# One kernel for attention, an MLP and a routed expert layer: the stores of a unit's four output tiles no longer wait for each other

### Which function is being tuned?

```python
x = attention(q, k, v)                         # reshaped to 1536 tokens x 512
h = np.maximum(x @ w_in, 0.0)                  # 512 -> 2048
x = (h * h) @ w_out                            # 2048 -> 512
noisy = x @ w_gate + log1p(exp(x @ w_noise)) * noise
top2, top2_w = two best of 8 experts, softmax over the two
for e in range(8):
    for k in range(2):
        mask = top2[:, k] == e
        h = np.maximum(x[mask] @ w1[e], 0.0)   # 512 -> 1024
        out[mask] += top2_w[mask, k, None] * (h @ w2[e])
```

### What does the change do?

- POOL no longer waits for a store before it issues the next of the same unit. It waits for all stores of the unit before ahead of a unit's first store.
- The semaphore y_stored becomes two, one for each buffer of y_sb. ACT and DVE wait on these.
- Stores of one unit must then not touch the same row. DVE writes every row number of 1536 or more, and every shared row of tiles 1 and 3 in units 0 and 7, to a number of its own, 1536 + 128 t + partition (`spare`). In unit_meta three dependent instructions take the place of one. CAP grows from 1664 to 2048 rows; SP zeroes 16 blocks of out in place of 13.
- POOL makes the constants `spare` and `again` at the start: one memset, four iotas and two memsets more.
- POOL reads `over` ahead of unit 2, and not after the last store. The wait for the last stores moves to SP, behind its overflow loop.

```diff
-CAP = N_TOK + P
+CAP = N_TOK + 4 * P
...
-        own = mem.place("own", [P, UT], F32)
+        row_facts = mem.place("row_facts", [P, 4, UT], F32)
+        own, again, spare, tok_f = (row_facts[:, i, :] for i in range(4))
...
+            for i in range(2):
+                sp.wait_ge(y_stored[i], 16 * (UT // 2) * N_EXP)
...
             pool.memset(own[:, :], 1.0).then_inc(pool_steps, 1)
-            pool.wait_ge(pool_steps, 7)
+            pool.memset(again[:, :], 0.0).then_inc(pool_steps, 1)
+            pool.wait_ge(pool_steps, 8)
+            for t in range(UT):
+                pool.iota(spare[:, t:t + 1], [[0, 1]], base=t * P, channel_multiplier=1, allow_small_or_imprecise_dtypes=True)
+                if t in (1, 3):
+                    pool.memset(again[0:ROWS_OFF[t - 1] + P - ROWS_OFF[t], t:t + 1], float(N_TOK))
...
             for u in range(N_EXP):
+                if u == 2:
+                    pool.wait_ge(tables_ready, 1)
+                    over = pool.value_load(tables[0:1, T_ALL:T_ALL + 1], min_val=0, max_val=OVER)
+                if u > 0:
+                    pool.wait_ge(y_stored[0], 16 * (UT // 2) * u)
+                    pool.wait_ge(y_stored[1], 16 * (UT // 2) * u)
                 for t in range(UT):
-                    n = UT * u + t
-                    pool.wait_ge(e_y, n + 1)
+                    pool.wait_ge(e_y, UT * u + t + 1)
                     pool.wait_ge(e_meta, 4 * u + 2 * (t // 2) + 2)
-                    store(u, n, u % 2, t)
-                    pool.wait_ge(y_stored, 16 * (n + 1))
-            pool.wait_ge(tables_ready, 1)
-            over = pool.value_load(tables[0:1, T_ALL:T_ALL + 1], min_val=0, max_val=OVER)
+                    store(u, UT * u + t, u % 2, t)
...
-                    act.wait_ge(y_stored, 16 * (n - 1))
+                    act.wait_ge(y_stored[t % 2], 16 * (UT // 2) * u + 16 * (t // 2))
...
-                dve.tensor_copy(meta_tok[r, s, ts].unsqueeze(2), xg[r, ts, COL_TOK:COL_TOK + 1]).then_inc(e_meta, 1)
+                k, place = 2 * u + half, spare[r, ts]
+                tok, extra = tok_f[r, 0:2], tok_f[r, 2:4]
+                if not isinstance(k, int) or k > 0:
+                    dve.wait_ge(e_meta, 2 * k)
+                    carry(dve)
+                if is_wide(u):
+                    dve.tensor_copy(tok.unsqueeze(2), xg[r, ts, COL_TOK:COL_TOK + 1]).then_inc(meta_tok_step, 1)
+                else:
+                    dve.tensor_tensor(tok.unsqueeze(2), xg[r, ts, COL_TOK:COL_TOK + 1], again[r, ts].unsqueeze(2),
+                                      ALU.max).then_inc(meta_tok_step, 1)
+                dve.wait_ge(meta_tok_step, 2 * k + 1)
+                carry(dve)
+                dve.scalar_tensor_tensor(extra, tok, float(N_TOK), place, ALU.is_ge, ALU.mult).then_inc(meta_tok_step, 1)
+                dve.wait_ge(meta_tok_step, 2 * k + 2)
+                carry(dve)
+                dve.scalar_tensor_tensor(meta_tok[r, s, ts], tok, float(N_TOK), extra, ALU.min, ALU.add).then_inc(e_meta, 1)
...
-                            dve.wait_ge(y_stored, 16 * UT * u)
+                            dve.wait_ge(y_stored[0], 16 * (UT // 2) * u)
+                            dve.wait_ge(y_stored[1], 16 * (UT // 2) * u)
                             unit_meta(u + 1, (u + 1) % 2, u + 1, t // 2, 64 * (u + 2))
```

More of the change, by code:

```diff
@@ L246, in build @@
         e_l1, e_h_hi, e_h_lo = sem("e_l1"), sem("e_h_hi"), sem("e_h_lo")
-        e_l2, e_y, y_stored = sem("e_l2"), sem("e_y"), sem("y_stored")
+        meta_tok_step = sem("meta_tok_step")
+        e_l2, e_y, y_stored = sem("e_l2"), sem("e_y"), [sem("y_stored0"), sem("y_stored1")]
         e_yT, e_yrows = sem("e_yT"), sem("e_yrows")
@@ L523, in split @@
                 n_split[0] += 1
-                pool.wait_ge(pool_steps, 7 + n_split[0])
+                pool.wait_ge(pool_steps, 8 + n_split[0])
                 pool.tensor_tensor(piece(w_lo, s, i), piece(w_raw, s, i), piece(w_hi, s, i).bitcast(F32),
@@ L550, in store @@
                                         in_=y_sb[0:rows, n % 2, :], in_offset=None, compute_op=ALU.add,
-                                        bounds_check=CAP - 1).then_inc(y_stored, 16)
+                                        bounds_check=CAP - 1).then_inc(y_stored[n % 2], 16)
             pool.wait_ge(out_zeroed, 16 * (CAP // P))
             for u in range(N_EXP):
+                if u == 2:
[4 more added lines that the diff above has]
+                    pool.wait_ge(y_stored[1], 16 * (UT // 2) * u)
                 for t in range(UT):
-                    n = UT * u + t
-                    pool.wait_ge(e_y, n + 1)
+                    pool.wait_ge(e_y, UT * u + t + 1)
                     pool.wait_ge(e_meta, 4 * u + 2 * (t // 2) + 2)
-                    store(u, n, u % 2, t)
-                    pool.wait_ge(y_stored, 16 * (n + 1))
-            pool.wait_ge(tables_ready, 1)
-            over = pool.value_load(tables[0:1, T_ALL:T_ALL + 1], min_val=0, max_val=OVER)
+                    store(u, UT * u + t, u % 2, t)
             with pool.Fori(0, OVER) as j:
@@ L567, in _ @@
                         carry(pool)
+                        for i in range(2):
+                            pool.wait_ge(y_stored[i], 16 * (UT // 2) * j + 16 * ((UT * N_EXP + t + 1 - i) // 2))
+                            carry(pool)
                         store(j + N_EXP, t, 0, t)
-                        pool.wait_ge(y_stored, 16 * UT * j + 16 * (UT * N_EXP + t + 1))
+                    for i in range(2):
+                        pool.wait_ge(y_stored[i], 16 * (UT // 2) * j + 16 * (UT // 2) * (N_EXP + 1))
                         carry(pool)
@@ L734, in rows_result @@
                 act.wait_ge(e_meta, 4 * u + 2 * (t // 2) + 2)
-                act.wait_ge(y_stored, 16 * (n - 1))
+                act.wait_ge(y_stored[t % 2], 16 * (n // 2))
                 act.activation(y_sb[0:PART, t % 2, :], ps[0:PART, X_BANKS[t % 2], :], ACT.Copy,
@@ L1198, in _ @@
                         input_lo(u, t)
-                    dve.wait_ge(y_stored, 16 * UT * j + 16 * UT * N_EXP)
+                    dve.wait_ge(y_stored[0], 16 * (UT // 2) * j + 16 * (UT // 2) * N_EXP)
+                    dve.wait_ge(y_stored[1], 16 * (UT // 2) * j + 16 * (UT // 2) * N_EXP)
                     carry(dve)
```

### What does the profiler show before the change?

One profiled execution on the slowest core, in us unless ns is written; L12 is line 12 of the kernel. 1 busy time (PEld: TensorE's weight loads), 2 busy tenths in 40 slices (PEclk: granted clock), 3 DMA queues, 4 the chain that ended last, 5 costly groups with the idle time before them and its releaser, 6 DMA issues.

```text
span 764.6 us, 12376 instructions
## 1 busy us (share of the span) xinstructions
PE 712.1 (93%) x4940; PEld 629.0 (82%) x4940; DVE 316.2 (41%) x728; ACT 286.8 (38%) x557; POOL 113.7 (15%) x100
## 2 busy tenths in 40 slices
PE   5589997999999999999998699999999999999991
PEld 4478875888788887888878698999999999999980
DVE  5488872542222442224555117443434252525200
ACT  3446762432122321223344125344444344435310
POOL 5192000000000031000310402002120202020221
PEclk9888998999999999999999799999999999999996
DMA  7954628920000011001615424554555537371232
GB/s 236 328 171 137 215 73 289 385 94 1 0 1 1 2 63 51 0 0 44 245 70 220 155 60 117 177 200 99 144 168 150 155 90 221 95 224 23 28 46 29
DMA packets 39379, 91.89 MB, mean 120 GB/s; under 512 B 6680, under 2 KB 6680, under 8 KB 39320
## 3 DMA queue, kind: packets, MB, share of 16 engines
q1 hardware_dynamic: 32792, 77.43, 29.6%
q0 software_dynamic: 6528, 13.66, 9.0%
HBM read 67.03 MB, written 24.03 MB: 119 GB/s over the span
## 4 chain that ended last, share of the span: by engine, by line
PE 84%; DVE 5%; DMA 4%; ACT 3%; issue 1%; POOL 1%; SPq 0%; DVEq 0%; ACTq 0%; POOLq 0%
PE ps L1419 19%; PE ps L1342 18%; PE ps L1332 17%; PE ps L1450 14%; PE ps L1434 5%; PE ps L1225 2%; PE ps L1407 2%; PE ps L1257 2%; DMA k_sb<-kT 2%; ACT s_probs L592 2%; DVE s_inv L848 1%; PE ps L1462 1%; PE ps L1238 1%; PE ps L1239 1%; PE ps L1359 1%
## 5 line engine op out<-in xcount | busy, mean ns | idle before, releaser
L1120 DVE SCALAR_TENSOR_TENSOR hT_lo<-ps,hT_hi 128x416 fp32r<-128x416 f32 (+2 forms) x64 | 37.1, 590 | 134.7 <-ACT hT_hi L709 132.5
L1068 DVE TENSOR_TENSOR w_lo<-w_raw,w_hi 128x2048 fp32r<-128x2048 f32 x36 | 82.5, 2291 | 22.2 <-ACT w_hi L671 22.2
L549 POOL DMA_INDIRECT out<-y_sb,meta_tok x32 | 51.6, 1614 | 268.4 <-ACT y_sb L736 188.3
L952 DVE SCALAR_TENSOR_TENSOR g_sb<-ps,g_sb 128x512 f32<-128x512 f32 x48 | 33.2, 692 | 119.3 <-ACT g_sb L637 118.1
L637 ACT ACTIVATE g_sb<-ps 128x512 f32<-128x512 f32 x48 | 28.7, 598 | 143.2 <-PE ps L1332 141.5
L537 POOL DMA_INDIRECT expert_rows<-x_rows,slots_i x24 | 26.9, 1119 | 343.7 <-DVE slots_i L1058 337.3
L1342 PE MATMUL ps<-w_hi,gT_hi 128*128 128x512 f32 x192 | 76.6, 399 | 0.6 <-DVE gT_lo L954 0.5
L1342 PE MATMUL ps<-w_lo,gT_hi 128*128 128x512 f32 x192 | 75.9, 395 | 0.0
L1342 PE MATMUL ps<-w_hi,gT_lo 128*128 128x512 f32 x192 | 75.7, 394 | 0.0
L1450 PE MATMUL ps<-hT_hi,w_hi 128*128 128x416 f32 x192 | 69.6, 363 | 0.0
L671 ACT ACTIVATE w_hi<-w_raw 128x2048 fp32r<-128x2048 f32 x36 | 69.1, 1919 | 0.0
(11 more groups left out here) (173 smaller groups left out, 1247.7 us busy)
## 6 DMA issues: line engine op xcount, KB each, us to landing
w_raw<-w SPq DMA_DIRECT2D x32, 1024.0 KB, 8.6
v_sb<-v SPq DMA_DIRECT2D x8, 832.0 KB, 5.5
expert_rows<-pad_rows SPq DMA_DIRECT2D x24, 262.0 KB, 4.5
xg<-expert_rows SPq DMA_DIRECT2D x24, 212.9 KB
w_raw<-w_in SPq DMA_DIRECT2D x4, 1024.0 KB, 7.9
w_raw<-w_out SPq DMA_DIRECT2D x4, 1024.0 KB, 11.5
vt_sb<-v_tail SPq DMA_DIRECT2D x8, 480.0 KB, 7.2
k_sb<-kT SPq DMA_DIRECT2D x8, 456.0 KB, 8.1
```

What stands on the lines that cost most here:

```text
L549: pool.indirect_dma_start(out=out, out_offset=bass.IndirectOffsetOnAxis(ap=meta_tok[0:rows, s, t:t + 1], axis=0), in_=y_sb[0:rows, n % 2, ...
L952: dve.scalar_tensor_tensor(g_sb[:, b, :], ps[:, 4 + b, :], 0.0, g_sb[:, b, :], ALU.max, ALU.mult).then_inc(m_sq, 1)
L1068: dve.tensor_tensor(piece(w_lo, s, i), piece(w_raw, s, i), piece(w_hi, s, i).bitcast(F32), ALU.subtract).then_inc(ready, 1)
L1120: dve.scalar_tensor_tensor(hT_lo[:, fs[0]:fs[-1] + 1, cols], ps[:, H_BANKS[i % 3], 0:len(fs) * n].rearrange("p (f s) -> p f s", s=n), 0.0, ...
```

### How long did it take before?

| | us |
|---|---|
| median of three runs | 767.47 (765.35 to 767.96) |
| the profiled execution | 766.44 |
| its span, first to last instruction | 764.6 |
| mean granted TensorE clock | 0.967 of full speed |
| PE busy, share of the span | 93% |
| POOL busy, share of the span | 15% |

### What happened to the run time?

The edit saved 1.0% of the run time.

The changed kernel takes 759.39 us (median of four runs, 758.78 to 759.84), beside 766.82 for the kernel before in its four (765.35 to 767.96): 0.9899 of the time, interval 0.9877 to 0.9921, or 7.4 us less. (The interval is at 95%. A ratio in this text is that of the compared runs as recorded, and can differ by up to 0.002 from the quotient of the two medians.) 761.2 was forecast, 1.8 more. The profiled execution took 759.45 us, with a span of 757.5. A second set of runs of the same kernel gave 0.9877 (0.9843 to 0.9910; 760.06 beside 769.37).

The account below looks back on a forecast made before the run. PE was taken to bound the kernel except in the tail, where POOL's waits, loop and DRAIN follow the last computation. Tail gain 6.3 us, additions 0: 767.47 - 6.3 = 761.2 us; own range 760.5 to 762.8, wider range 758.8 to 767.0.

Parts of the forecast that it names:

- PE sets the stage, the waits are free: Expert stage: PE fills each unit's 39.66 us; store waits of 32.4 us on ACT and 22.4 on DVE cost nothing.
- Step 1: Tail: the last store starts at 749.28 and not at 750.33, 1.05 us saved.
- Step 2: Tail: POOL no longer waits for the last landing, so its loop begins at 749.07 in place of 755.4.
- Step 3: Tail: POOL's overflow loop keeps its seven empty turns and 4.35 us, ending at 753.4.
- Step 4: POOL's closing DRAIN is fixed work of 4.65 us, ending at 758.1; if it first waits for the landing, 758.45.
- tied to the last store: Rival: POOL's DRAIN ends 14.1 us behind the last store's start, so only 1.05 us are saved: 766.4, chance 0.15.
- Step 5: End: SP's new wait is over at 753.8, 4.3 us ahead of POOL's DRAIN, and costs nothing.
- The additions: DVE row numbers, POOL constants and SP blocks, taken as 0; uncovered, DVE's 7.2 us and POOL's 1.55 would show.
- The serial stores: Rival: on POOL each store still starts only when the last has landed; 5.3 us saved, 762.2, chance 0.06.
- The DRAIN that pays for each store not waited for: Rival: POOL's closing DRAIN takes 4.65 us for each of unit 7's four stores, 18.6 us: 775.1, chance 0.04.
- The shrinking DRAIN: Rival: POOL's closing DRAIN shrinks to ACT's, SP's wait ends the kernel 10.5 us sooner: 757.0, chance 0.04.
- DVE's row numbers reached PE: Rival: DVE's longer row numbers delay PE in every unit, + 7.2 - 6.3: 768.4, chance 0.04.

Follow-up runs that it names:

- experiment 1: The changed kernel, but POOL waits for each store before the next and reads `over` behind the last one: 1.0014 of the kernel before.
- experiment 2: The kernel before with serial stores; POOL waits ahead of the next store, `over` is read early, SP waits for the last landing: 763.23 us, 0.9922.
- 9: The kernel before with two semaphore instructions more at the start of POOL's program: 770.67 us in one run.
- experiment 3: The changed kernel, but POOL waits for the landing of its last stores ahead of its overflow loop: 765.09 us, 0.9939 of the kernel before.
- experiment 7: The changed kernel with a DRAIN of POOL's ahead of unit 7's first store: 756.2 us, 0.9819 of the kernel before.
- experiment 6: The changed kernel without POOL's 24 scatters and 32 stores, POOL raising their semaphores instead: 747.96 us in one run.
- experiment 5: The changed kernel with POOL's overflow loop under one test of `over`, one branch in place of seven empty turns: 0.9877 of the kernel before.
- 11: The changed kernel with both a DRAIN of POOL's ahead of unit 7's first store and the overflow loop under one test: 0.9848 of the kernel before.

### Why was the prediction right?

The direction held, and the size within its range: 759.39 us lies in the range of 758.8 to 767.0, near its lower end, but outside the 760.5 to 762.8 that the forecast gave for its own case. Of the 1.8 us between 761.2 and 759.39, 1.1 are gain that it had too small (6.3 against 7.4). The other 0.7 are no merit or fault of it: the median of the kernel before is 766.82 with its fourth run, and was 767.47 in the three that the forecast started from. By the steps on record:

- **PE sets the stage, the waits are free.** Right. 41 us of waits for stores left the stage (18.4 of ACT's, 22.4 of DVE's) and a unit kept its 39.66 us.
- **Step 1, the last store sooner.** Right in kind, and 1.16 us against 1.05 in the profiled pair (2.67 less 1.51). But that the sum fitted this pair was partly luck, as the kernel before in that one profile was its mildest case: the six profiles with serial stores were 2.67, 3.4, 3.55, 4.65, 5.06 and 5.6 us late, the six overlapping ones that store unit 7 all 1.5. The forecast has stores that take 4.5 us between tiles 5.6 apart. A serial store costs its landing and then 0.77 us more to the next start, 5.3 with the 4.49 of the earlier trace rows and as much as the tiles' distance with 4.8, so a chain that is late stays late; in experiments 1, 2 and 9 the third store of unit 7 even took 6.3, 5.7 and 6.0 us to land (in 1 the last two start 7.1 us apart, 746.76 and 753.88). So overlap is worth 1.2 to 4.1 us at the last store. That and the quicker loop are what the change has over experiment 2.
- **Step 2, POOL doesn't wait.** Right: the loop starts 0.2 us ahead of the store (749.5 and 749.73), and `over` costs nothing there.
- **Step 3, the loop keeps 4.35 us.** Wrong in size. It took 752.6 - 749.5 = 3.1, which is 1.2 us of the 1.4 that the forecast was short. I had carried a duration over without asking whether an empty loop can change its pace. It can, and experiments 1 and 2 show that neither of the moved waits is the cause.
- **Step 4, the DRAIN is its own work.** Right: 4646 and 4642 ns, and it follows the loop (experiment 3), not the landing. "Wait for the landing, then 4.65" and "tied to the last store" both fall. What the forecast missed is what the work is: a fixed amount for each of 56 DMAs.
- **Step 5, SP's wait is free.** Right in the changed kernel: it ends at 754.2, 3.0 us ahead of the DRAIN. The forecast also said that it would be the end if the DRAIN were gone; in experiment 7 it is.
- **The additions.** The zero was not refuted, but neither was it shown: in sum they bring nothing that can be told, and that sum has the quicker loop in it (experiment 1). Where the rows price a single term, there was less room than thought. The rows of DVE at unit 1's first call, and the hT_lo whose bank PE needs next:

```profile
462.49 0.15 DVE L1129 TENSOR_TENSOR meta_w<-xg,ones 104x2 f32<-104x2 f32 x1
462.56 0.16 DVE L1138 COPY row_facts<-xg 104x2 f32<-104x2 f32 x1
462.87 0.16 DVE L1144 SCALAR_TENSOR_TENSOR row_facts<-row_facts 104x2 f32<-104x2 f32 x1
463.17 0.16 DVE L1147 SCALAR_TENSOR_TENSOR meta_tok<-row_facts 104x2 uint32<-104x2 f32 x1
463.29 2.29 DVE L1085 TENSOR_TENSOR w_lo<-w_raw,w_hi 128x2048 fp32r<-128x2048 f32 x1
...
475.15 1.09 DVE L1153 SCALAR_TENSOR_TENSOR hT_lo<-ps,hT_hi 128x416 fp32r<-128x416 f32 x2
```

  The dependent instructions start 0.31 us apart, and not 0.21 as in the earlier trace rows. From the first of the call to the w_lo behind it 0.80 us pass, where it was 0.14: a call grows by 0.66 us and not 0.45, 10.6 us over 16 such calls and not 7.2. hT_lo starts 475.15, its first half is done near 475.7, and PE is at the bank at 476.25 (the row below): 0.55 us are left of the 1.5 of the earlier trace rows. In the router DVE still waits for ACT, for 1.74 us where it was 2.35, and its step behind that wait starts 5.02 us behind the copy to g_sb as before (410.34 - 405.32 and 409.24 - 404.22). At the start the constants are ready at 11.46 + 0.28 = 11.74, and the first transpose stands at 12.92, ahead of its old 12.96: seven instructions moved them by 0.38 us, less than even the lower bound of 0.7.

```profile
476.25 0.92 PE L1454 MATMUL ps<-xgT_hi,w_hi 128*128 128x416 f32 x4
```

```profile
410.34 0.18 DVE L999 TENSOR_SCALAR r_t<-r_u 128x32 f32<-128x32 f32 x1 [1.74 <-ACT r_u L674]
```

```profile
11.46 0.28 POOL L517 TENSOR_SCALAR_AFFINE_SELECT before<-before 128x128 f32<-128x128 f32 x1
...
12.92 0.30 PE L1273 MATMUL ps<-ident,s_probs 128*128 128x128 f32 x1 [0.92 <-ACT s_probs L609]
```

**The rivals.** The tied DRAIN fell with experiment 3. The serial stores fell with unit 6's rows, though their price of 5.3 us was borne out by experiment 2, which is that case. The DRAIN that pays for each store not waited for fell: four were never waited for, and it lasted 4642 ns. The shrinking DRAIN didn't come about here; what the Trainium skill states in "VectorE: DVE Perf Modes", section "The DRAIN you can't avoid", some 12 ns on every engine, is close to ACT's 8 ns, below POOL's 46 ns in experiment 6, and off by 4.6 us behind 56 indirect DMAs. DVE's row numbers reached PE nowhere from unit 1's second layer on; ahead of it the scatter is too large to say.

**A better version.** Experiment 7, the changed kernel with one DRAIN more, has the lowest ratio: 756.2 us in four runs, 0.9819 of before. Next to it on the same chip the changed kernel had 760.06 and 0.9877. The two intervals overlap a little (0.9776 to 0.9861 and 0.9843 to 0.9910); the rows of the tail, 6.9 beside 9.3 us, say the same with 2.4 us.

### What carries over to other kernels?

What an engine does behind its last piece of real work (a wait, a read, a loop with nothing in it, a closing DRAIN) adds up one to one where no other engine covers it; look there first when a change to the stores can't help the middle. But taking one piece out pays only until the next thing bounds the end, and the piece behind it can grow, as in experiment 5. A wait whose result only the end of the program needs belongs on an engine that is idle, not ahead of one that still has a loop and a DRAIN to run. And a clean-up whose size goes by the work issued can be done in parts: an early DRAIN in an idle stretch, then the landing of the last store is the floor, which experiments 7 and 11 reached.

### What was not expected of the hardware?

- POOL's DRAIN: 4642 to 4646 ns behind 56 indirect DMAs, 4315 behind 52, 46 behind none: 82 ns for each. One begun while a store is still being issued took 7217 ns; about 1 us of that is unexplained. One with little to do ended 0.2 us behind the landing of the last store, twice (experiments 7 and 11).
- An empty turn of POOL's loop takes 0.44 us in the kernels with the additions and 0.58 in those without. The loop's control is the same in both, and its body, which does differ, is never entered. The cause is open.
- Small DVE instructions, each waiting for the one ahead through a semaphore, start 0.31 us apart here; dependent ones in the router of the kernel before start 0.21 apart.
- The landing of a store was not a constant in the serial kernel before, though none overlapped another: 4.5 to 9.2 us over its 32 stores, half of them at most 4.7.
